# A fused attention and two-layer mixer on one core: the matmuls of a pair of heads in five runs, not seven, with the scores in another order

**Profiler page.** The page is one execution under the profiler, slowest core; times in us unless marked ns, Lnnn a source line. Parts: engine busy times, 40 slices in busy tenths (PEclk is TensorE's granted clock), DMA queues, the critical chain, the costliest instruction groups (busy, mean ns, idle before and its releaser), DMA issues.

```text
span 766.7 us, 12726 instructions
## 1 busy us (share of the span) xinstructions
PE 759.0 (99%) x4650; PEld 630.2 (82%) x4650; DVE 333.2 (43%) x656; ACT 242.4 (32%) x616; POOL 208.8 (27%) x170
## 2 busy tenths in 40 slices
PE   8999999999999999999999999999999999999998
PEld 4666666698989889898989999888888888888898
DVE  5677788845545464554573314221230221222030
ACT  6777788833232323232205222200210120020020
POOL 1344455633434343444450197000000000000000
PEclk9999999999999999999999999999999999999999
DMA  7566666330000000000044000000000100100010
GB/s 230 194 194 194 207 197 195 127 110 0 1 0 0 0 0 0 0 0 0 0 164 165 1 0 2 0 1 27 27 0 0 55 0 0 55 0 0 0 56 29
DMA packets 26740, 42.78 MB, mean 56 GB/s; under 512 B 3664, under 2 KB 15952, under 8 KB 26192
## 3 DMA queue, kind: packets, MB, share of 16 engines
q1 hardware_dynamic: 26704, 42.29, 16.8%
HBM read 37.49 MB, written 4.79 MB: 55 GB/s over the span
## 4 chain that ended last, share of the span: by engine, by line
PE 95%; DMA 3%; SPq 0%; DVE 0%; issue 0%; ACT 0%; DVEq 0%; ACTq 0%
PE PS L400 78%; PE PS L460 6%; PE PS L428 6%; PE PS L475 2%; PE PS L490 2%; DMA SPREAD<-inverse 2%; DMA inverse<-PT 1%; PE PS L591 1%; DMA QR<-in_qT 1%; PE PS L594 0%; SPq L323 0%; DVE XU L722 0%; ACT PT L932 0%; DVE NMAX L675 0%; SPq L334 0%
## 5 line engine op out<-in xcount | busy, mean ns | idle before, releaser
L1026 ACT ACTIVATE HH<-PS 128x512 fp32r<-128x512 f32 (+1 forms) x60 | 33.3, 555 | 245.1 <-PE PS L400 245.1
L400 PE MATMUL PS<-UL,C_HI 128*128 128x512 f32 (+1 forms) x240 | 88.3, 368 | 0.0
L400 PE MATMUL PS<-UH,C_HI 128*128 128x512 f32 (+1 forms) x240 | 88.3, 368 | 0.0
L400 PE MATMUL PS<-UH,C_LO 128*128 128x512 f32 (+1 forms) x240 | 88.3, 368 | 0.0
L400 PE MATMUL PS<-HH,C_HI 128*128 128x512 f32 (+1 forms) x240 | 88.3, 368 | 0.0
L400 PE MATMUL PS<-HH,C_LO 128*128 128x512 f32 (+1 forms) x240 | 88.3, 368 | 0.0
L922 ACT ACTIVATE PR<-PS,NMAX 128x64 f32<-128x64 f32 (+2 forms) x144 | 74.9, 526 | 18.5 <-DVE NMAX L675 17.5
L884 DVE SCALAR_TENSOR_TENSOR HL_FRONT<-PS,HH 128x512 fp32r<-128x512 f32 (+1 forms) x50 | 31.9, 638 | 96.6 <-ACT HH L1026 96.6
L400 PE MATMUL PS<-HL_FRONT,C_HI 128*128 128x512 f32 (+1 forms) x200 | 73.6, 368 | 0.0
L675 DVE TENSOR_REDUCE NMAX<-PS 128x1 f32<-128x64 f32 (+2 forms) x144 | 64.3, 484 | 19.2 <-PE PS L428 18.6
L1036 POOL TENSOR_TENSOR XL<-RB,XH 128x384 fp32r<-128x384 f32 x48 | 51.0, 1080 | 73.0 <-ACT XH L943 73.0
(11 more groups left out here) (104 smaller groups left out, 1418.3 us busy)
## 6 DMA issues: line engine op xcount, KB each, us to landing
KR<-in_kT SPq DMA_DIRECT2D x15, 576.0 KB, 4.8
C_RAW<-in_w_c SPq DMA_DIRECT2D x2, 3072.0 KB, 10.7
QR<-in_qT SPq DMA_DIRECT2D x15, 320.0 KB, 4.9
SPREAD<-inverse SPq DMA_DIRECT2D x32, 144.0 KB, 3.0
VB<-in_v SPq DMA_DIRECT2D x16, 256.0 KB, 4.0
out<-XU SPq DMA_DIRECT2D x4, 1024.0 KB, 3.9
WKR_RAW<-in_w_kr SPq DMA_DIRECT2D x8, 384.0 KB, 4.3
WV_RAW<-in_w_v SPq DMA_DIRECT2D x8, 256.0 KB, 4.8
```

Source lines behind the costliest of these rows:

```text
L400: last = nc.tensor.matmul(o, a, b, start=start and i == 0, stop=stop and i == n - 1)
L1026: nc.scalar.activation(HH[:, f, 0:width], PS[:, f % 3, 0:width], ACT.Relu).then_inc(h_hi, 1)
```

**Starting point.**

| | before |
|---|---|
| median of three runs | 769.29 us |
| profiled execution, its span | 768.58 us, 766.7 us |
| granted TensorE clock over the span | 1.00 |
| TensorE busy, whole span | 759.0 us (99%) |
| TensorE idle in 0 to 10, 10 to 20, 20 to 40, 40 to 60 us | 3.01, 0.45, 0.95, 0.18 us |
| TensorE idle in 60 to 120 us | 0.00 us |
| VectorE, ScalarE busy in 80 to 100 us | 16.12, 15.98 us of 20 |
| chain of waits, 43.28 to 127.67 us | TensorE's own work alone |
| first matmul of the projections (L400) | 157.96 us |

**Task.**

```python
def attn(q, k, v):                     # 4 batches, 8 heads, 576 positions, 64 features
    scores = q @ k.T / sqrt(64)
    scores = where(row // 64 >= column // 64, scores, -1e9)     # causal in blocks of 64
    e = exp(scores - max(scores))
    return (e / (sum(e) + 1e-9)) @ v
x = attn(q, k, v)                      # heads side by side: 4 x 576 x 512
xp = x shifted by one position
k = relu((mu_k * x + (1 - mu_k) * xp) @ w_k)
x = sigmoid((mu_r * x + (1 - mu_r) * xp) @ w_r) * (k * k @ w_v)
u = x + (relu(x.T @ w_tok1) @ w_tok2).T
out = u + relu(u @ w_ch1) @ w_ch2
```

**Change tried.** The groups of transposes are formed and ordered anew. A step is now transposes of blocks 3, 4, 5 and the inverses; scores 3, 4, 0, 1, 5, 2; the other transposes; scores 6, 7, 8; weighted sums. The first pair starts with score 3, then 0, 1, 2, 4, and so on, and its keys and queries come in three pieces each. Scores 0 to 2 share a bank with the front weighted sum, and the diagonal of each block is given by `SWAPPED`. The front sum is made of four column pieces instead of three. VectorE and ScalarE follow the new order, ScalarE copies five groups (four of them 512 columns), VectorE two. The queue of DMAs puts values and queries between the inverses' way out and their way in, the weights are split piece by piece, and the mix of the first tile's chunks is split by ScalarE and GpSimd one step later.

```diff
 
-GROUPS = ((0, 1), (2, 3), (5,), (4,), (8,), (8,), (7,), (6,))
-IN_BACK_BANK, WITH_INVERSES = 4, 5
-GROUP_OF = (0, 0, 1, 1, 3, 2, 7, 6, 5)
-BY_ACT, BY_DVE = (0, 1, 2, 5, 7), (3, 4, 6)
+FIRST_SCORES, SCORES = (3, 0, 1, 2, 4, 5, 6, 7, 8), (3, 4, 0, 1, 5, 2, 6, 7, 8)
+FIRST_MAXIMA, MAXIMA = (3, 0, 1, 2, 4, 5, 6, 7, 8), (3, 4, 5, 0, 1, 2, 6, 7, 8)
+FIRST_EXPS, EXPS = (3, 2, 0, 1, 4, 5, 6, 7, 8), (3, 4, 5, 2, 0, 1, 6, 7, 8)
+SCORE_BANK = (6, 6, 6, 0, 1, 2, 0, 1, 2)
+SCORE_AT = (0, BLOCK, 3 * BLOCK, 0, 0, 0, 0, 0, 0)
+SWAPPED = (1, 1, 1, 1, 0, 0, 0, 1, 0, 1)
+
+
+GROUPS = (((3, 0), (3, 1), (5, 1), (5, 2)), ((4, 0), (4, 1), (4, 2), (5, 0)), ((8, 4),),
+          tuple((7, b) for b in range(4)), tuple((6, b) for b in range(4)),
+          ((0, 0), (1, 0), (2, 0), (2, 1)), tuple((8, b) for b in range(4)))
+PIECES = ((),) + tuple((n,) for n in range(12)) + ((12, 13), (14, 15), ())
+TURNED_BANK = (4, 3, 5, 5, 4, 3, 7)
+THREES, FOURS, INVERSE, SEVENS, SIXES, SMALL, EIGHTS = range(7)
+FRONT = (THREES, FOURS, SMALL)
+GROUP_OF = (SMALL, SMALL, SMALL, THREES, FOURS, FOURS, SIXES, SEVENS, EIGHTS)
+BY_ACT, BY_DVE = (THREES, FOURS, INVERSE, SIXES, SEVENS), (SMALL, EIGHTS)
 
 
 def program(nc, qT, kT, v, mu_k, mu_r, w_kr, w_v, w_t1, w_t2, w_c1, w_c2, const, out):
...
-        def count(it, s, j):
-            return it * 18 + 9 * s + j
+        def place_in(it, s, j, firsts, orders):
+
+            first = isinstance(it, int) and it * 2 + s == 0
+            return it * 18 + 9 * s + (firsts if first else orders).index(j) + 1
+
+        def scored(it, s, j):
+
+            return place_in(it, s, 2 if j < 2 else j, FIRST_SCORES, SCORES)
+
+        def maximum_of(it, s, j):
+            return place_in(it, s, 2 if j < 2 else j, FIRST_MAXIMA, MAXIMA)
+
+        def raised(it, s, j):
+
+            return place_in(it, s, j, FIRST_EXPS, EXPS)
 
...
+            w, b = width(j), SCORE_BANK[j]
+            return PS[:, b, SCORE_AT[j]:SCORE_AT[j] + w] if w <= 512 else PS[:, b:b + 2, 0:w // 2]
...
-            sp.dma_start(KR[:, 0, :, 4 * BLOCK:S], kT[0][:, :, 4 * BLOCK:S]).then_inc(k_in[0], 16)
+            sp.dma_start(KR[:, 0, :, 4 * BLOCK:6 * BLOCK], kT[0][:, :, 4 * BLOCK:6 * BLOCK]).then_inc(second_key, 16)
+            sp.dma_start(QR[:, 0, MIDDLE, :], qT[0][:, MIDDLE, :]).then_inc(second_query, 16)
+            sp.dma_start(KR[:, 0, :, 6 * BLOCK:S], kT[0][:, :, 6 * BLOCK:S]).then_inc(k_in[0], 16)
             sp.dma_start(QR[:, 0, LATE, :], qT[0][:, LATE, :]).then_inc(q_in[0], 16)
...
             for n in range(PAIRS):
                 inverses_out(*divmod(n, 2))
+                if n + 1 < PAIRS:
+                    values(*divmod(n + 1, 2))
+                if n + 4 < PAIRS:
+                    queries(*divmod(n + 4, 2))
                 inverses_in(*divmod(n, 2))
+                for i in PIECES[n]:
+                    weights(i)
                 if n + 3 < PAIRS:
                     keys(*divmod(n + 3, 2))
-                if n + 4 < PAIRS:
-                    queries(*divmod(n + 4, 2))
-                if n + 2 < PAIRS:
-                    values(*divmod(n + 2, 2))
-                if n % 2 and n < PAIRS - 4 or n == PAIRS - 4:
-                    weights((n + 2) // 2)
+                if n == 3:
+                    sp.dma_start(MU[:, 0, :], mu_k.rearrange("(c p) -> p c", p=P), allow_slow_non_contiguous=True).then_inc(mu_in, 16)
+                    sp.dma_start(MU[:, 1, :], mu_r.rearrange("(c p) -> p c", p=P), allow_slow_non_contiguous=True).then_inc(mu_in, 16)
...
@@ -404,60 +422,70 @@
 
             def scores(it, s, j):
                 pair = it * 2 + s
-                if j == 0 and pair == 0:
+                prior = divmod(pair - 1, 2)
+                if j == 3 and pair == 0:
                     pe.wait_ge(first_key, 16)
                     pe.wait_ge(first_q, 1)
-                elif j == 0:
+                elif j == 3:
                     pe.wait_ge(k_in[s], it * 16 + 16)
                     if pair == 1:
-                        pe.wait_ge(first_q, 3)
+                        pe.wait_ge(first_q, 4)
                     else:
                         pe.wait_ge(q_kept, pair - 1)
                 elif j == 4 and pair == 0:
+                    pe.wait_ge(second_key, 16)
+                    pe.wait_ge(first_q, 2)
+                elif j == 6 and pair == 0:
                     pe.wait_ge(k_in[0], 16)
-                    pe.wait_ge(first_q, 2)
-
-                if j == 6 and pair:
-                    pe.wait_ge(pt_act, kept_by_act(*divmod(pair - 1, 2), WITH_INVERSES))
-                pe.wait_ge(exp_done, count(it, s, j) - (2 if j in (0, 1, 2, 8) else 3) + E_FREE)
-                w, bank = width(j), bank_of(s, j)
+                    pe.wait_ge(first_q, 3)
+
+                if j in (3, 4, 5) and pair:
+                    pe.wait_ge(exp_done, raised(*prior, {3: 6, 4: 7, 5: 8}[j]) + E_FREE)
+                elif j == 0 and pair > 1:
+                    pe.wait_ge(x_front_done, pair * 3 - 3 + XF_FREE)
+                elif j == 6:
+                    pe.wait_ge(exp_done, raised(it, s, 3) + E_FREE)
+                elif j == 8:
+                    pe.wait_ge(exp_done, raised(it, s, 5) + E_FREE)
+                    if pair:
+                        pe.wait_ge(pt_dve, kept_by_dve(*prior, SMALL))
+                elif j == 7:
+                    pe.wait_ge(exp_done, raised(it, s, 4) + E_FREE)
+                w, bank, at0 = width(j), SCORE_BANK[j], SCORE_AT[j]
                 for c, (lo, hi) in enumerate([(0, w)] if w <= 512 else [(0, w // 2), (w // 2, w)]):
-                    swapped = (j + c) % 2
+                    swapped = SWAPPED[j + c]
                     for h in range(2):
                         rows = slice(DH, P) if h != swapped else slice(0, DH)
-                        last = nc.tensor.matmul(PS[DH * h:DH * h + DH, bank + c, 0:hi - lo], QS[rows, s, j + c, :],
+                        last = nc.tensor.matmul(PS[DH * h:DH * h + DH, bank + c, at0:at0 + hi - lo], QS[rows, s, j + c, :],
                                                 KR[rows, s, swapped, lo:hi], start=True, stop=True)
                 last.then_inc(s_ready, 1)
 
             def turn(it, s, g):
 
                 pair = it * 2 + s
-                pe.wait_ge(exp_done, count(it, s, GROUPS[g][-1]) + 1 + E_FREE)
-                if g == WITH_INVERSES:
+                prior = divmod(pair - 1, 2)
+                if g == THREES:
+                    pe.wait_ge(exp_done, raised(it, s, 5 if pair else 8) + E_FREE)
+                    if pair:
+                        pe.wait_ge(pt_act, kept_by_act(*prior, SIXES))
+                elif g == FOURS:
+                    pe.wait_ge(exp_done, raised(it, s, 8) + E_FREE)
+                elif g == INVERSE:
                     pe.wait_ge(rinv_done, pair + 1)
-                    if pair < PAIRS - 1:
-                        pe.wait_ge(exp_done, count(*ahead(it, s, 1), 2) + 1 + E_FREE)
-                elif g == IN_BACK_BANK:
+                    if pair:
+                        pe.wait_ge(pt_act, kept_by_act(*prior, SEVENS))
+                elif g == SEVENS:
+                    pe.wait_ge(exp_done, raised(it, s, 7) + E_FREE)
+                    pe.wait_ge(pt_act, kept_by_act(it, s, INVERSE))
+                elif g == SIXES:
+                    pe.wait_ge(pt_act, kept_by_act(it, s, THREES))
+                elif g == SMALL:
+                    pe.wait_ge(pt_act, kept_by_act(it, s, FOURS))
+                else:
                     pe.wait_ge(x_back_done, pair + XB_FREE)
-                elif g == 0 and pair:
-                    pe.wait_ge(pt_dve, kept_by_dve(*divmod(pair - 1, 2), 6))
-                elif g == 1 and pair:
-                    pe.wait_ge(pt_act, kept_by_act(*divmod(pair - 1, 2), 7))
-                elif g in (2, 3):
-                    pe.wait_ge(pt_act, kept_by_act(it, s, g - 2))
-                elif g == 6:
-                    pe.wait_ge(pt_act, kept_by_act(it, s, 2))
-                elif g == 7:
-                    pe.wait_ge(pt_dve, kept_by_dve(it, s, 3))
-                if g < 2:
-                    blocks = [(j, b) for b in range(g + 1) for j in GROUPS[g]]
-                elif g == WITH_INVERSES:
-                    blocks = [(8, 4)]
-                else:
-                    blocks = [(GROUPS[g][0], b) for b in range(min(GROUPS[g][0] // 2 + 1, 4))]
-                for n, (j, b) in enumerate(blocks):
+                for n, (j, b) in enumerate(GROUPS[g]):
                     first = POFF[j] + P * b
-                    last = nc.tensor.matmul(PS[:, turned_bank_of(s, g), P * n:P * n + P], PR[:, first:first + P],
+                    last = nc.tensor.matmul(PS[:, TURNED_BANK[g], P * n:P * n + P], PR[:, first:first + P],
                                             IDF[:, :], is_transpose=True, start=True, stop=True)
                 last.then_inc(t_ready, 1)
 
...
-                pe.wait_ge(pt_act, kept_by_act(it, s, 2))
```

(162 more changed lines are left out.)

29 lines of the change are left out of this document (8 added, 21 removed).

**Effect.** The kernel now needs 0.52% less time.

The changed kernel takes 765.58 us (median of 20 runs, 763.22 to 768.64) against 769.16 us for the kernel before, timed beside it 20 times: a ratio of 0.9948, 95% interval 0.9937 to 0.9958, or 4.0 us less (the medians alone differ by 3.6 us). The profiled execution took 764.01 us with a span of 762.2 us, at a granted TensorE clock of 1.00.

A forecast was written before the change was run, and what follows sets the result against it. The prediction took TensorE to set the attention stage's pace: 6 us less from its step, 1 us taken off for steps that don't fit and 0.5 us gained at the start gave 763.6 us, between 760 and 769.

The forecast's parts named there:

- The price of runs: TensorE's attention step: merged transposes save 0.14 us, merged scores 0.28 us, weighted sums cost 0.02 us; 0.40 us a pair, 15 times.
- ScalarE keeps up: Between attention steps: the last exponential ends about at the next step's start, and its fifth transpose comes 0.6 us later.
- The way to be slower: Exponentials, copies and reciprocals hold up first transposes: 0.8 us in each of 15 steps, 775 us; slower by over 0.5%: 0.11.
- the 0.67 us of the prediction: In the kernel before, the last exponential ended at 77.15 us, taken as 0.67 us ahead of the next step.
- The 1 us taken off for this close fit: Allowance over the attention steps: 1 us lost where the last exponential doesn't come in time for the next step's transposes.
- The start: Between 10 and 60 us: early stalls of some 1.6 us shrink a little, counted as 0.5 us gained.
- The inverses behind the start: Attention steps: inverses leave 2.5 us earlier in the step but are wanted about 1 us earlier, so early stalls shrink.

**Why the prediction was right, and which of its terms were not.**

**The main cause.** TensorE, which had no idle time in 60 to 120 us of the kernel before, got a shorter step: 8.75 us for 9.16 where neither waits, 15 times, 6.15 us. With score 2 put back between two groups of transposes, in TensorE's order alone, the step was 9.37 us and the kernel took 773.07 us against 765.58, 7.5 us more. The prediction added up 6 us for the step, 0.5 us gained at the start and 1 us lost in steps where the rest doesn't keep up, 5.5 us in all (taken from 769.29 us this is 763.8 us; it said 763.6). The profiled executions differ by 4.5 us: 6.15 us from the step, 1.07 us gained up to the start of the sixth step, 1.79 us lost in the ten steps behind it, and 0.96 us lost in the last step, which the prediction left out. The timed difference is 4.0 us by its ratio.

**The price of runs: right, in its parts too.** The prediction priced a transpose at 0.11 us, a score column on the longer diagonal at 1.66 ns and the start of a run at 0.14 to 0.17 us, and so came to 0.14 us less for the transposes, 0.28 less for the scores and 0.02 more for the weighted sums, 0.40 us a step. From start to start the transposes took 0.14 us less, the scores 0.28 less and the weighted sums 0.01 more, 0.41 us. With score 2 set apart, the same prices gave a step of 9.38 us, and 9.37 was measured: 0.47 us for score 2 (0.49 worked out) and 0.15 us for the second start of transposes (0.14). The Trainium skill says under TensorEngine Tiling (Array Packing), Key Properties, that a change of the tiling mode drains TensorE, and that different tiles can run at the same time. The trace agrees on the tiles: 1344 score columns on two diagonals, 704 on the longer, take 1.34 us. That the 0.14 to 0.17 us of a start are that drain, no run here sets apart.

**ScalarE keeps up: right.** The way to be slower was that the last exponential, now wanted by the fifth transpose of the next step, holds TensorE up by 0.8 us a step. It ends 0.60 us ahead of the step in the changed kernel, and 0.60 before (the 0.67 us of the prediction takes the end from one view and the step from another). No step but the first waits for it. The 1 us taken off for this close fit wasn't lost there; the 1.79 us were lost in waits for the inverses.

**The start: the sign right, both its parts mis-sized.** The prediction expected the early stalls to shrink a little, 0.5 us, as the inverses leave earlier. They shrank by 2.52 us: the first five steps took 2.65 us beyond 9.16 us each in the kernel before and 0.13 us beyond 8.75 each in the changed one. But the first transposes begin at 12.50 us for 11.05, 1.45 us later, which the prediction didn't have: in the first step they wait for all nine exponentials of pair 0 (1.93 us), where the old order had six transposes to do meanwhile. Together that is 1.07 us gained. Letting four of those transposes go early left 0.78 us of them instead of 1.18 behind the last exponential, and no difference in the time that is clear of noise. That the first pair's keys and queries now come in three pieces isn't to blame: with two pieces the first transposes came at 13.16 us, no earlier.

**The last step: left out.** It has no scores to fill in, so the fourth group of transposes waits 0.9 us for ScalarE's copies and the weighted sums 0.4 us for VectorE's; the step takes 7.33 us for 6.37. With the first of these waits taken away TensorE waited 1.2 us for GpSimd's last weights instead, so nothing was gained.

**The inverses behind the start: underrated.** The prediction had them leave earlier and only shrink the stalls. In three of the ten steps behind the sixth's start they came back too late, and the ten took 2.28 us beyond 8.75 each, where the kernel before lost 0.49. The inverses now leave 2.0 us into the step instead of 4.4 and must be back within about 7.5 us instead of 6.7. How they travel matters more than that: with values and queries put behind the way in, the write out of 4.5 KB stood right behind 576 KB of keys and took 5.3 us, the trip 10.1 us, and the kernel 771.04 us, more than the whole gain lost. With the new queue alone the kernel before took 784.72 us, 15 us more, since trips of 6.9 to 8.8 us were then too long in twelve steps. So the new queue is no gain of its own, and of two places for values and queries under the new order the one chosen is better. Whether the old queue would have let the shorter step through as well isn't shown, as it wasn't run with the new order. The Trainium skill says under DMA: Bandwidth & Descriptors, Queues, rings and completion order, that each DMA engine consumes the descriptors of a ring in order; the trace agrees, in that the leg that stands behind the large transfers is the slow one.

**What stays open.** Why three steps of the changed kernel have a trip of 8.1 to 8.4 us and the others don't isn't settled: with seven eighths of the weights not fetched, two steps waited still. Taking away keys or queries wasn't tried. The profiled execution (764.01 us) is 1.6 us below its kernel's median. In 11 of the 20 executions the mean granted clock was 0.997 or 0.998, with a median of 766.14 us, and in nine, the profiled one among them, 1.00, with 764.49 us. The difference is about what a lowered clock behind one late inverse cost in another kernel (1.6 us, last section), but only one execution was profiled, so where the others lose it isn't known. The kernel before shows the same in 11 of 24 executions (769.89 us, and 768.48 us for those at 1.00).

**What to carry to other kernels.**

When one engine is busy all the time, price its starts: fit the time of its runs by their length, from the start of one to the start of the next, and merge runs whose start and unshared columns cost the most; here that forecast a step, and each of its parts, to 0.02 us. Then look at the first and the last round by themselves, where the merged order has nothing to fill in with. And where a small transfer makes a round trip through DRAM, fix its place in the queue together with the moment at which it leaves: ask what was issued right ahead of each leg.

**What the runs showed of the hardware.**

A memset on GpSimd stopped VectorE. In the kernel that zeroes the weights at the start, the scaling of the first queries, 0.29 us in the changed kernel, lasted until the memset beside it ended (timeline: start us, us, engine):

```profile
1.85 5.22 POOL L1104 MEMSET WKR_RAW<- 128x6144 f32 x1 [0.97 <-DVE PR L811]
4.29 2.93 DVE L813 TENSOR_SCALAR QS<-QR 128x256 f32<-128x256 f32 x1 [2.49 <-DMA QR<-in_qT]
```

It ends at 7.22 us, right behind the memset's 7.07. A second one, beside the next memset (7.01 to 10.67 us), took 2.35 us and ended at 10.74, while the maximum of a score (TENSOR_REDUCE) that ran beside it took 0.42 us, as in the changed kernel. The Trainium skill has this under SBUF — State Buffer, Who interferes with whom: a VectorE instruction in a two-port mode and a GpSimd instruction block each other for a whole instruction, and `tensor_scalar` is one that can be in such a mode; the trace agrees.

TensorE's clock can fall after a wait inside a busy stretch. In the kernel whose first pair comes in two pieces TensorE, busy before, waited 1.95 us for late inverses up to 70.05 us, and the granted clock (behind the busy times) was 0.55 and 0.65 over the next 4.5 us, so for a part of them at the lower of its two levels, 1.2 for 2.4 GHz:

```profile
66.00:70.00 4.00, 2.10 (x23) 1.30 (x19) 0.91 (x5) 1.24 (x3) 0.07 (x1) 1.00 0.72 225
70.00:71.50 1.50, 1.45 (x16) 0.88 (x16) 0.99 (x3) 1.07 (x4) 1.42 (x2) 0.55 0.64 195
71.50:74.50 3.00, 3.00 (x24) 2.82 (x24) 1.48 (x5) 1.11 (x5) 1.79 (x1) 0.65 0.85 229
```

The scores behind the wait took 1.49 us for 0.88 and the sixteen transposes 2.92 for 1.91: a late inverse cost 1.6 us on top of its own wait. In the changed kernel, with waits of at most 0.6 us there, the clock stayed at 1.00. The length of the wait alone doesn't decide: after 1.43 us, with values and queries behind the inverses' way in, the clock was 0.53 and 0.68 (117.08 to 121.50 us), while after 1.40 us, with the first and last step loosened (up to 33.80 us), and after 1.93 us at the start of the changed kernel (up to 12.50 us) it was 1.00.
